# Attention followed by a dense mixture of experts: the second expert product as seven products of quarter blocks, with the weight sums made in the first token block

**Trace summary.** One profiled execution on the slowest core, in us unless ns is written; L12 is line 12 of the kernel. 1 busy time (PEld: TensorE's weight loads), 2 busy tenths in 40 slices (PEclk: granted clock), 3 DMA queues, 4 the chain that ended last, 5 costly groups with the idle time before them and its releaser, 6 DMA issues.

```text
span 1031.3 us, 13778 instructions
## 1 busy us (share of the span) xinstructions
PE 1000.4 (97%) x5580; PEld 891.4 (86%) x5580; DVE 331.5 (32%) x629; ACT 272.7 (26%) x723; POOL 269.9 (26%) x261
## 2 busy tenths in 40 slices
PE   7999999979999999999999999999999999999998
PEld 6777777779999999999999999999999999999997
DVE  6788877761222112221222122221222122212221
ACT  6888888841111111111111111111111111111110
POOL 6677777766000004600000064000000820000000
PEclk9999999999999999999999999999999999999999
DMA  3222222413000001300000022000000200000000
GB/s 100 76 75 74 76 75 75 129 62 106 1 1 1 1 1 55 109 1 1 1 1 1 1 82 83 1 1 1 1 1 1 82 1 31 31 1 31 31 31 31
DMA packets 30846, 37.62 MB, mean 36 GB/s; under 512 B 22208, under 2 KB 22208, under 8 KB 30784
## 3 DMA queue, kind: packets, MB, share of 16 engines
q1 hardware_dynamic: 30784, 36.74, 11.6%
HBM read 32.02 MB, written 4.72 MB: 36 GB/s over the span
## 4 chain that ended last, share of the span: by engine, by line
PE 89%; ACT 6%; DVE 3%; issue 1%; POOL 1%; POOLq 0%; DVEq 0%
PE banks L651 39%; PE banks L732 39%; PE banks L612 3%; PE banks L633 3%; ACT probs L362 2%; PE banks L593 2%; ACT pT_hi L368 2%; PE banks L595 1%; DVE neg_max L448 1%; ACT x_moved L374 1%; DVE pT_lo L462 1%; PE banks L645 1%; DVE x_sum L472 1%; PE banks L667 1%; POOL w_lo L326 0%
## 5 line engine op out<-in xcount | busy, mean ns | idle before, releaser
L732 PE MATMUL banks<-w_hi,h 128*128 128x512 f32 x1152 | 389.7, 392 | 0.0
L487 DVE SCALAR_TENSOR_TENSOR h<-banks,h 128x384 fp32r<-128x384 f32 x192 | 107.1, 558 | 644.3 <-ACT h L386 644.2
L386 ACT ACTIVATE h<-banks 128x384 fp32r<-128x384 f32 x192 | 94.5, 492 | 706.0 <-PE banks L651 706.0
L651 PE MATMUL banks<-x_lo,w_hi 128*128 128x384 f32 x768 | 259.0, 337 | 3.7 <-POOL w_lo L326 2.9
L651 PE MATMUL banks<-x_hi,w_hi 128*128 128x384 f32 x768 | 259.1, 337 | 0.0
L651 PE MATMUL banks<-x_hi,w_lo 128*128 128x384 f32 x768 | 258.0, 336 | 0.0
L732 PEld LDWEIGHTS banks<-w_hi,h 128*128 128x128 f32 x1152 | 216.2, 188 | 40.3
L732 PE MATMUL banks<-w_lo,h 128*128 128x512 f32 x576 | 227.5, 395 | 0.0
L323 POOL TENSOR_SCALAR w_hi<-w_raw 128x1024 fp32r<-128x1024 f32 x32 | 33.6, 1050 | 499.7 <-PE banks L732 499.7
L651 PEld LDWEIGHTS banks<-x_lo,w_hi 128*128 128x128 f32 x768 | 144.3, 188 | 12.7 <-POOL w_lo L326 3.3
L651 PEld LDWEIGHTS banks<-x_hi,w_lo 128*128 128x128 f32 x768 | 144.2, 188 | 8.3
(11 more groups left out here) (61 smaller groups left out, 629.8 us busy)
## 6 DMA issues: line engine op xcount, KB each, us to landing
w_raw<-w SPq DMA_DIRECT2D x32, 512.0 KB, 3.4
qk_raw<-qk SPq DMA_DIRECT2D x15, 608.0 KB, 4.7
v_raw<-v SPq DMA_DIRECT2D x32, 160.0 KB, 2.7
out<-total SPq DMA_DIRECT2D x18, 256.0 KB, 2.1
qk_raw<-qk SPq DMA_DIRECT2D x1, 320.0 KB, 2.8
qk_raw<-qk SPq DMA_DIRECT2D x1, 288.0 KB, 3.4
gate_raw<-gates SPq DMA_DIRECT2D x1, 36.0 KB, 2.6
```

What stands on the lines that cost most here:

```text
L386: nc.scalar.activation(h_hi[g % 2], banks[:, bank, 0:UNIT], ACT.Relu).then_inc(h_hi_ready, 1)
L487: nc.vector.scalar_tensor_tensor(h_lo[g % 2], banks[:, bank, 0:UNIT], 0.0, h_hi[g % 2].bitcast(F32), ALU.max, ALU.subtract).then_inc(h_lo_ ...
L651: last = nc.tensor.matmul(banks[:, bank, 0:UNIT], a[g][:, 0, c * P:(c + 1) * P], b[:, at:at + UNIT], start=c == 0 and i == 0, stop=c == KC ...
L732: last = nc.tensor.matmul(banks[:, t, :], a[g % 2][:, rows], b[g][:, 1, :], start=g == 0 and i == 0, stop=g == GROUPS - 1 and i == 2)
```

**Timings so far.**

| what | value |
| --- | --- |
| time, median of 3 | 1034.26 us (1033.12 to 1034.46) |
| the profiled execution's own time | 1033.05 us |
| its span | 1031.3 us |
| TensorE busy | 1000.4 us, 97% |
| VectorE / ScalarE / GpSimd busy | 331.5 / 272.7 / 269.9 us |
| share of the chain that ended last: first product, second product (lines 651 and 732) | 39%, 39% |
| moved by DMA | 37.62 MB, mean 36 GB/s |
| granted TensorE clock | 1.0 |

**Computes.**

```python
p = domain_probs / (domain_probs.sum(-1, keepdims=True) + 1e-09)
out = np.zeros((N, D), dtype=np.float32)        # N = 2304, D = 512
for e in range(E):                              # E = 4
    h = np.maximum(x @ w1[e], 0.0)              # w1[e] is 512 x 1024
    out += p[:, e:e + 1] * (h @ w2[e])          # w2[e] is 1024 x 512
```

**Change tried.** The expert part is turned round: the outer loop goes over five blocks of tokens (four of 512, one of 256), the inner one over 16 stages, each with 256 hidden columns of one expert, so that there are 80 steps in all. The gate is multiplied into h, not into the product, and all experts add into the same banks. In the first token block a step makes the second product plainly, with 512 columns to a matmul. In the other four blocks h is cut into four blocks (two halves of the tokens by two groups of 128 hidden columns), w2 into four (two groups of hidden columns by two halves of the 512 output columns), and the second product is made by the Winograd form of Strassen's method from seven products of such blocks or of their sums, with 256 columns to a matmul. Each product has a bank of its own, and at the end of a token block VectorE puts the four quarters of the output together from the seven banks. The first matmul into a bank is 512 columns wide, its second half multiplying a column of zeros, to clear the bank. The sums of the w2 blocks are made and split in the first token block, stored to DRAM, and read back in every later one.

A step reads w1 (128 partitions of 1024 words, 0.52 MB) and w2 (0.52 MB) from DRAM; in the last four blocks it also reads the parts of the sums (2 x 0.52 MB). There are two buffers of each. ScalarE makes the hi parts and VectorE the lo parts of weights and h; GpSimd has no part in it any more. In the one queue of DMA issues, a step's loads stand ahead of the stores of sums and output. The core of the diff:

```diff
+    UNIT = 512
...
+    token_blocks = [(at, min(UNIT, N - at)) for at in range(0, N, UNIT)]
...
+        A11, S3, A12, A22, S1, S2, S4, A21 = range(8)
+        B12, B11, B22, B21, T1, T2, T3, T4, ZERO = range(9)
+        BLOCKS_A = 7
+        sums_d = nc.dram_tensor("sums_d", (STAGES, P, 2, 4 * HD), F32, kind="Internal").ap()
...
+        PRODUCTS = ((1, A11, B11), (2, A12, B21), (7, S3, T3), (4, A22, T4), (5, S1, T1), (6, S2, T2), (3, S4, B22))
+        FIRST_PART = 4
...
+        READ_BY = {2: 1, 6: 2, 7: 3, 4: 4, 5: 6, 3: 7}
...
+            def load_w1(s):
+                wait(sp, up_done, 2 * (s - 1))
+                sp.dma_start(w1_raw[s % 2][:, :, :], w1[s % STAGES]).then_inc(w1_loaded[s % 2], 16)
+            def load_w2(s):
+                r = s % 2
+                wait(sp, product_done, products(s - 2) if s >= 2 else 0)
+                if s == 1:
+                    sp.wait_ge(x_done[LAST], PAIRS)
+                if plain(s - 2) and s >= 2:
+                    sp.wait_ge(sums_kept, 32 * (s - 1))
+                sp.dma_start(w2_raw[r][:, 0:4, :], w2[s % STAGES]).then_inc(w2_loaded[r], 16)
+                if not plain(s):
+                    sp.wait_ge(sums_kept, 32 * (s % STAGES + 1))
+                    for n, t in enumerate((w2_hi, w2_lo)):
+                        sp.dma_start(t[r][:, T1:T1 + 4, :].rearrange("p n d -> p (n d)").bitcast(F32),
+                                     sums_d[s % STAGES, :, n, :]).then_inc(sums_loaded[r], 16)
+            def keep_sums(s):
+                r = s % 2
+                sp.wait_ge(sums_ready, s + 1)
+                for n, t in enumerate((w2_hi, w2_lo)):
+                    sp.dma_start(sums_d[s, :, n, :],
+                                 t[r][:, T1:T1 + 4, :].rearrange("p n d -> p (n d)").bitcast(F32)).then_inc(sums_kept, 16)
+            def load_gates(b):
+                at, size = token_blocks[b]
+                wait(sp, h_out, 2 * STAGES * (b - 1))
+                if b == 1:
+                    sp.wait_ge(x_done[LAST], PAIRS)
+                for e in range(E):
...
+            load_w1(0)
+            load_w2(0)
+            load_w1(1)
+            for s in range(STEPS):
+                b, i = s // STAGES, s % STAGES
+                if s > 0:
+                    if s + 1 < STEPS:
+                        load_w1(s + 1)
+                    load_w2(s)
+                if 1 <= s <= STAGES:
+                    keep_sums(s - 1)
+                if i == 2 and b + 1 < BLOCKS:
+                    load_gates(b + 1)
+                if i == 1 and b > 0:
+                    store_block(b - 1)
+            store_block(BLOCKS - 1)
...
+            def w1_hi_of(s):
+                act.wait_ge(w1_loaded[s % 2], 16 * (s // 2 + 1))
+                nc.scalar.copy(w1_hi[s % 2][:, :, :], w1_raw[s % 2][:, :, :]).then_inc(w1_hi_done, 1)
+            def w2_hi_of(s):
+                r = s % 2
+                act.wait_ge(w2_loaded[r], 16 * (s // 2 + 1))
+                nc.scalar.copy(w2_hi[r][:, 0:T1, :], w2_raw[r][:, 0:T1, :]).then_inc(w2_hi_done, 1)
+            def sums_hi_of(s):
+                r = s % 2
+                act.wait_ge(w2_summed, 4 * (s + 1))
+                nc.scalar.copy(w2_hi[r][:, T1:ZERO, :], w2_raw[r][:, T1:, :]).then_inc(sums_hi_done, 1)
+            def h_hi_of(s, part):
+                half = token_blocks[s // STAGES][1] // 2
+                r = s % 2
...
+                    first, end, summed = ((A11, A12, 1), (A12, S1, 0), (S1, A21, 4))[part]
+                    if part == 1:
+                        act.wait_ge(h_out, 2 * s + 2)
+                    else:
+                        act.wait_ge(h_summed, 4 * (s - STAGES) + summed)
+                if part == 0:
+                    wait(act, product_done, products(s - 2) if s >= 2 else 0)
+                nc.scalar.copy(h_hi[r][:, first:end, 0:half], h_sum[r][:, first:end, 0:half]).then_inc(h_hi_done, 1)
...
+            def keep_p1(b):
+                rows = token_blocks[b][1] // (2 * P)
+                act.wait_ge(product_done, products(STAGES * (b + 1) - 1, place_in(1)))
+                wait(act, p_out, OUTS * (b - 2) + 2 if b > 1 else 0)
+                nc.scalar.copy(p1_kept[:, 0:rows, :],
+                               banks[:, P_BANK[1], 0:rows * HD].rearrange("p (t d) -> p t d", d=HD)).then_inc(p1_out, 1)
...
+            for s in range(STEPS):
+                b, begins = s // STAGES, s > 0 and s % STAGES == 0
+                if s > 0 and s + 1 < STEPS:
+                    w1_hi_of(s + 1)
+                h_hi_of(s, 0)
+                if begins and b > 1:
+                    keep_p1(b - 1)
+                w2_hi_of(s)
+                if plain(s):
+                    sums_hi_of(s)
+                h_hi_of(s, 1)
+                if not plain(s):
+                    h_hi_of(s, 2)
+                if begins and b == 1:
+                    for t in range(UNIT // P):
+                        plain_output(t)
+            keep_p1(BLOCKS - 1)
...
+            def w1_lo_of(s):
+                r = s % 2
+                dve.wait_ge(w1_hi_done, s + 1)
+                nc.vector.tensor_tensor(w1_lo[r][:, :, :], w1_raw[r][:, :, :], w1_hi[r][:, :, :].bitcast(F32),
+                                        ALU.subtract).then_inc(w1_ready, 1)
+            def w2_lo_of(s):
+                r = s % 2
+                dve.wait_ge(w2_hi_done, s + 1)
+                first = 0
+                if plain(s):
+                    dve.wait_ge(w2_summed, 4 * s + 4)
+                else:
+                    first = B11
+                nc.vector.tensor_tensor(w2_lo[r][:, first:T1, :], w2_raw[r][:, first:T1, :],
+                                        w2_hi[r][:, first:T1, :].bitcast(F32), ALU.subtract).then_inc(w2_ready, 1)
+            def w2_sums(s):
+                raw = w2_raw[s % 2]
+                dve.wait_ge(w2_loaded[s % 2], 16 * (s // 2 + 1))
+                if s >= 2:
+                    dve.wait_ge(sums_kept, 32 * (s - 1))
+                nc.vector.tensor_tensor(raw[:, T1, :], raw[:, B12, :], raw[:, B11, :], ALU.subtract).then_inc(w2_summed, 1)
+                nc.vector.tensor_tensor(raw[:, T3, :], raw[:, B22, :], raw[:, B12, :], ALU.subtract).then_inc(w2_summed, 1)
+                dve.wait_ge(w2_summed, 4 * s + 1)
+                nc.vector.tensor_tensor(raw[:, T2, :], raw[:, B22, :], raw[:, T1, :], ALU.subtract).then_inc(w2_summed, 1)
+                dve.wait_ge(w2_summed, 4 * s + 3)
+                nc.vector.tensor_tensor(raw[:, T4, :], raw[:, T2, :], raw[:, B21, :], ALU.subtract).then_inc(w2_summed, 1)
+            def sums_lo_of(s):
+                r = s % 2
+                dve.wait_ge(sums_hi_done, s + 1)
+                nc.vector.tensor_tensor(w2_lo[r][:, T1:, :], w2_raw[r][:, T1:, :], w2_hi[r][:, T1:ZERO, :].bitcast(F32),
+                                        ALU.subtract).then_inc(sums_ready, 1)
...
+            def hidden(s, g):
+                b, e = s // STAGES, s % STAGES // STAGES_OF_EXPERT
+                size = token_blocks[b][1]
+                half = size // 2
+                r = s % 2
+                if g == 0:
+                    wait(dve, product_done, products(s - 2) if s >= 2 else 0)
+                    if s % STAGES == 0:
+                        dve.wait_ge(gate_loaded, 16 * E * (b + 1))
+                if plain(s):
+                    dst = h_sum[r][:, 2 * g:2 * g + 2, :]
+                elif g == 0:
+                    dst = h_sum[r][:, A11:A21 + 1:A21 - A11, 0:half]
+                else:
+                    dst = h_sum[r][:, A12:A22 + 1, 0:half]
+                dve.wait_ge(up_done, 2 * s + g + 1)
+                nc.vector.scalar_tensor_tensor(dst, banks[:, UP_BANK, 0:size].rearrange("p (n t) -> p n t", n=2), 0.0,
+                                               gate[b % 2][:, e, 0:size].rearrange("p (n t) -> p n t", n=2),
+                                               ALU.max, ALU.mult).then_inc(h_out, 1)
+            def h_sums(s, which):
+                made = 4 * (s - STAGES)
+                half = token_blocks[s // STAGES][1] // 2
+                a = [h_sum[s % 2][:, n, 0:half] for n in range(BLOCKS_A + 1)]
+                if which == 0:
+                    dve.wait_ge(h_out, 2 * s + 1)
+                    nc.vector.tensor_tensor(a[S3], a[A11], a[A21], ALU.subtract).then_inc(h_summed, 1)
+                else:
+                    dve.wait_ge(h_out, 2 * s + 2)
+                    dve.wait_ge(h_summed, made + 1)
+                    nc.vector.tensor_tensor(a[S2], a[A22], a[S3], ALU.subtract).then_inc(h_summed, 1)
+                    nc.vector.tensor_tensor(a[S1], a[A21], a[A22], ALU.add).then_inc(h_summed, 1)
+                    dve.wait_ge(h_summed, made + 2)
+                    nc.vector.tensor_tensor(a[S4], a[A12], a[S2], ALU.subtract).then_inc(h_summed, 1)
...
+            def h_lo_of(s, part):
+                half = token_blocks[s // STAGES][1] // 2
+                r = s % 2
```

(175 more changed lines are left out.)

253 lines of the change are left out of this document (141 added, 112 removed).

**Estimate beforehand.** TensorE was taken to bound the kernel where the change acts, issuing one matmul after another in the expert part. The sum was 1034 - 35 + 2.5 + 4 + 2 + 22 = 1030 us, range 1008 to 1062.

**After the run.** Run time went up by 1.6%.

The changed kernel takes 1050.83 us (median of 4, 1048.32 to 1051.1) against 1034.36 us for the kernel before (1033.12 to 1034.81): ratio 1.0156, 95% interval 1.0138 to 1.0174. It is slower by 16.5 us. Forecast was 1030 us, range 1008 to 1062.

A forecast was written before the change was run, and what follows sets the result against it.

The forecast's parts named there:

- narrow matmuls keeping the rate per column: Expert part, second product: matmuls of 256 columns are not bound by weight loading and take 0.117 us each.
- a wide step of about 10.4 us that hides its loads: Steps of 512 tokens with sums: reading 2.1 MB takes 6.8 us at 307 GB/s, hidden under 10.4 us.
- loads that bind in the last block: Last token block: TensorE needs only 5.3 us a step, so its 16 steps wait for loads.
- 2.5 and 4 returned: Time coming back: widened first matmuls 2.5 us; VectorE's seven additions delaying the next h where token blocks change, some 4 us.
- The saving: Second product with seven block products: 0.6 us less in each of 48 steps, half in the last block's 16; 35 us.
- 22 for loads: Last token block: waits for loads cost about 22 us, with the first ones fetched ahead; the largest term.
- 2 for the end: End of the kernel: the last additions and the store take 2 us more than before.
- the stretch ahead of the experts: Before the first expert product: the sum, starting from 1034 us, has no term for any change there.
- the named way to slower: Queue sustains some 230 GB/s: last block 146 us, not about 107; time near 1065 us. Slower by over 0.2%: chance 0.38.

**Why the prediction was wrong.**

**Main cause of the slowdown: the loads of the last token block.** Each step there reads 2.1 MB and has only 5.44 us of work for TensorE. With the loads the steps took 7.2 us on average; with no load in that block, and all other work kept, they took 5.44 us and the kernel 1024.9 us instead of 1050.8 us, 0.9913 of the time before (0.9891 to 0.9936). The loads of this one block, a ninth of the tokens, cost 25.9 us and turn a gain into a loss.

**What was right.** The prediction counted on narrow matmuls keeping the rate per column, on a wide step of about 10.4 us that hides its loads, and on loads that bind in the last block. The wide step, of 512 tokens, took 10.52 us without a gap, at 205 GB/s. The three blocks with seven products gained 25.4 us against the old order, their changes included, where the terms of the prediction give 23.5 us (30 saved, 2.5 and 4 returned). The saving has another make-up than it was given. A plain step took 10.88 us, because a matmul of 512 columns starts every 0.227 to 0.229 us rather than 0.23; a step of seven products saves 0.36 us over it and not 0.6, since 256 columns take 0.1196 us and not 0.117. The plain step itself is 0.29 us shorter than the same work before, so that the first block gains 4.6 us, which was not forecast; no run shows where this comes from. That the two misses cancel is luck. (The saving was added up as 35 us; 0.6 us in 48 steps and 0.3 us in 16 make 33.6 us.)

**Where the 20.8 us went.** The forecast was 1030 us, 4 us less than before; 1050.8 us was measured. By stretches, the terms of the prediction and the difference of the two profiles are: ahead of the even steps 0 and +11.4 us; the first four blocks -23.5 and -30.0 us; the last 256 tokens and the end +19 us (5 saved, 22 for loads, 2 for the end) and +33.8 us. So two things failed.

**The step that failed: a term put at nothing, the stretch ahead of the experts.** The sum took the attention at its old length without a reason, though the diff puts the gate preparation and the first weight split into it. The first expert product started 9.5 us later (223.6 against 214.0 us), and even steps, those that follow at a constant distance, came another 1.9 us later. Nine tiny operations of VectorE, 4.2 us with their waits for one another, sat between two steps of the softmax, and four broadcast loads stood ahead of the next q and k, for which GpSimd then waited 5.0 us instead of 0.5. With the gate operations left out and the broadcasts behind the first weights, the first product started 7.5 us earlier and the kernel took 1044.2 us, 6.6 us less. Before the change the gates were made behind the attention, from 224.4 to 229.6 us, where TensorE waited 2.9 us for the first split weights and ran on without a gap afterwards. Of what is left, about 1.5 us appears at the last pair, where the first w1 is split; this is a reading of the trace, as no run took the split out. The 1.9 us go with a wait of 6.0 us in the first expert step and a clock at its lower level for 6.8 us in and behind it (granted 0.50 from 239.7 to 246.5 us; 1.00 before the change). This term of 11.4 us is more than half of the 20.8 us, and that gate work moves into the attention was to be seen in the whole diff.

**The term that was mis-sized: the last block, +19 us counted, +33.8 us measured.** Its loads were priced at 22 us and cost 25.9 us. They were worked out from a rate alone, 307 GB/s. While busy the queue did better: 24.83 MB in 84.1% of 85 us is 347 GB/s, at which 2.1 MB take 6.0 us, not 6.8 us. The Trainium skill, "DMA: Bandwidth & Descriptors", Specifications, gives about 358 GB/s as the limit of HBM for one core; the trace agrees in that the mean while busy here, 347 GB/s, stays below it. What the rate leaves open is latency: with two buffers a load is issued only when a step frees one, lands 5.5 us later, and passes two splits (the hi part on ScalarE, the lo part on VectorE) before h. With the sums of the w2 blocks not read in that block (48.5% of the queue's time, 3.7 us of landing) steps still took 6.35 us; so about half of the loss goes with the bytes of the sums, and the other half, as I read it, is the way from a free buffer to a split weight. That 22 us came near is luck: the rate was put too low and the latency at nothing.

The larger part of the miss in this block is not loads. Without any, it still takes 100.3 us to the end of the kernel: 16 steps of 5.44 us (5.3 were counted, 2.2 us in all) and 13.3 us beyond them at its two ends, where the kernel before had 2.5 us and the prediction added 2 us. At the front end the first step takes 11.5 us, with loads and without: it holds the wide second product of the step before, and TensorE waits 2.5 us in it for VectorE's additions and the next h. At the back end it is 9.6 us from the last h to the end, against 6.8 us before.

**The rivals.** That the queue sustains only 230 GB/s, the named way to slower, did not happen: it moved 293 GB/s on average over 85 us of the last block. Sixteen steps of 7.2 us make 115 us, between the 107 us counted and the 146 us of that rival (whose 39 us more would also give 1069 us, not the 1065 stated). That VectorE's order holds the last block up was tried: with the split of w2 behind h the wait moved to the split and the kernel took 1048.8 us, the same within the noise. That VectorE's and ScalarE's work is too much for a narrow step is ruled out by the 5.44 us without loads, with VectorE at 18.3 of 20 us. A further one is TensorE's lower clock: on average 0.988 was granted over the 1046.5 us of the profile, against 1.00 before, so it took at most 12.6 us of TensorE's time, 5.1 us of it in the last block and 6.8 us ahead of the even steps. It is no rival to the loads, since their 25.9 us are far more and without them it did not occur in that block; how much of the 11.4 us ahead of the experts came through it is not shown.

**What stays open.** Of the two ends of the last block nothing was tried. A third buffer for the weights, which might hide the latency and would leave the bytes, was not tried either, so the halves of the loads' cost are not shown apart. Nor were the gate operations and the broadcasts taken out one by one.

**What to carry to other kernels.**

When a change cuts the work of a step but not its loads, price the narrowest step by itself: there the bytes, and the way from a free buffer through landing and splits, must fit into the shortened work, and a last partial block can lose what all full ones gain. Follow every small operation that a diff moves to the engine and the moment it lands on; nine operations took 4.2 us in a stretch where their engine is on the path, while the like of them had lain beside other waits behind the attention. When a wait names an engine, follow it back to what that engine had waited for, since it may have been a load.

**What was not expected of the hardware.**

TensorE slows down after a short wait. The timeline of the changed kernel after the wait of 2.54 us:

```profile
959.62 0.28 PE L955 MATMUL banks<-x_hi,w_lo 128*128 128x256 f32 x1
959.74 0.28 PE L955 MATMUL banks<-x_hi,w_hi 128*128 128x256 f32 x1
...
960.25 0.41 PE L955 MATMUL banks<-x_hi,w_hi 128*128 128x256 f32 x1
960.46 0.41 PE L955 MATMUL banks<-x_lo,w_hi 128*128 128x256 f32 x1
...
963.51 0.28 PE L1078 MATMUL banks<-w_hi,h_lo 128*128 128x256 f32 x1
963.63 0.28 PE L1078 MATMUL banks<-w_lo,h_hi 128*128 128x256 f32 x1
```

Starts are 0.12 us apart, then 0.21 us until 963.24, then 0.12 us again: the lower of the two levels of the clock, 1.2 instead of 2.4 GHz. In the last block of this run the granted clock was 0.50 from 932.6 to 936.0, from 959.9 to 963.3 and from 1031.6 to 1035.0 us, and 1.00 between. With no loads in that block it was 1.00 throughout. The Trainium skill, "TensorE: Matmul & The Clock Gate", Part 1, says that the slow level is the default and that activity releases it; the trace agrees in that the lower clock is seen only in or right behind waits here, and shows besides that it may begin after work has been taken up again. A wait does not settle it: TensorE waited 1.67 us up to 932.92 us with the loads and up to 932.93 us without, and only the first of the two waits came with a lower clock.

A load's landing depends on what the queue holds: 512 KB landed in 3.7 us at 48.5% of the queue's time and in 5.5 us at 84.1%.
